# Sums of weights made by GpSimd in place of VectorE, for all units but the first two

## The diff under test

GpSimd makes the four sums of every fresh unit but units 0 and 1, with the same operations on the same blocks and the same waits, in its own order: steps 0 to 7 of `correct`, then the sums of unit 2, step 8, the sums of unit 3, and so on; then the twelve units of the second layer. VectorE keeps the sums of units 0 and 1. Before, VectorE's sums of unit u+1 stood in its program at the start of unit u.

```diff
-            for s in range(ALL_STEPS):
+            def correct(s):
                 z, done = s % 2, POOL_STEPS * s
...
+            def sum_weights(u):
+                z, f = u % 2, fresh_unit(u)
+                a11_, a21_ = w_raw[:, z, 0:2, 0:P], w_raw[:, z, 0:2, P:2 * P]
+                a12_, a22_ = w_raw[:, z, 2:4, 0:P], w_raw[:, z, 2:4, P:2 * P]
+                s1_, s2_, s3_, s4_ = [s_raw[:, z, n, :, :] for n in range(4)]
+                pool.wait_ge(w_loaded[z], 16 * (u // 2 + 1))
+                pool.wait_ge(w_lo_ready, 4 * (u - 2) + 3)
+                if fresh(u - 2):
+                    pool.wait_ge(s_spilled[z], 16 * s_spills(u - 2))
+                pool.wait_ge(s_raw_ready, 4 * f)
+                pool.tensor_tensor(s1_, a21_, a22_, ALU.add).then_inc(s_raw_ready, 1)
+                pool.tensor_tensor(s3_, a11_, a21_, ALU.subtract).then_inc(s_raw_ready, 1)
+                pool.wait_ge(s_raw_ready, 4 * f + 1)
+                pool.tensor_tensor(s2_, s1_, a11_, ALU.subtract).then_inc(s_raw_ready, 1)
+                pool.wait_ge(s_raw_ready, 4 * f + 3)
+                pool.tensor_tensor(s4_, a12_, s2_, ALU.subtract).then_inc(s_raw_ready, 1)
+
+            for s in range(LATE + 1):
+                correct(s)
+            for v in range(1, UNITS - 1):
+                sum_weights(v + 1)
+                if LATE + v < ALL_STEPS:
+                    correct(LATE + v)
+            for v in range(UNITS):
+                sum_weights(unit(TILES, v))
...
@@ VectorE
                     behind(v, 0)
-                    for n in range(4):
-                        sum_weights(u + 1, n)
                     behind(v, 1)
                     split_w(u + 1, 0)
```

More of the change, by code:

```diff
@@ L1694, in sum_weights @@
             def sum_weights(u, i):
-                if u >= ALL_UNITS or not fresh(u):
-                    return
                 z, f = u % 2, fresh_unit(u)
@@ L1703, in sum_weights @@
                     dve.wait_ge(w_loaded[z], 16 * (u // 2 + 1))
[L1704 to L1707, removed]
                 elif i >= 2:
```

## The program it belongs to

```python
kv  = einsum('bhsd,bhse->bhde', k, v)            # 4 batches, 8 heads, 576 positions, 64 wide
o   = einsum('bhsd,bhde->bhse', q, kv)
x   = o / sqrt(mean(o*o, -1) + 1e-6) * g_norm    # to 2304 tokens x 512
x   = ((x @ w_a) * (x @ w_b)) @ w_out            # 512 -> 1536 -> 512, all fp32
out = (sigmoid(x @ w_gate) * (x @ w_val)) @ w_out2
```

## Baseline

| | |
|---|---|
| time, median of 3 runs | 870.55 us (869.78 to 874.77) |
| the profiled execution's own time | 869.93 us |
| its span | 868.1 us |
| PE busy | 852.8 us (98%) |
| DVE busy | 663.4 us (76%) |
| ACT busy | 518.7 us (60%) |
| POOL busy | 13.8 us (2%) |
| DMA queue q1 | 190.28 MB, 65.0% of 16 engines' span |
| chain that ended last | PE 92%, DMA 3%, DVE 2%, issue 1%, SPq 1%, ACT 1% |

### Profiler output for the unedited kernel

How to read it: one execution, slowest core, us unless ns; L and a number is a source line. 1 busy time by engine, 2 the same in 40 slices (tenths; PEclk the granted TensorE clock), 3 DMA queues, 4 the chain that set the end, 5 groups by cost and what they waited for, 6 DMA issues and landing times.

```text
span 868.1 us, 17032 instructions
## 1 busy us (share of the span) xinstructions
PE 852.8 (98%) x6167; PEld 836.8 (96%) x6167; DVE 663.4 (76%) x1276; ACT 518.7 (60%) x1037; POOL 13.8 (2%) x54
## 2 busy tenths in 40 slices
PE   7999999999999999999999999999999999999998
PEld 4889989999999999999999999999999999999998
DVE  4878798855887895999986989895667885676673
ACT  5856665444666565766575565574656674656453
POOL 1100000000000000000000000000000000000000
PEclk9999999999999999999999999999999999999999
DMA  9783269894778881898982445785345685446286
GB/s 344 234 317 104 99 215 324 301 325 144 249 260 294 298 282 49 286 355 312 322 279 96 145 162 189 226 298 140 130 154 211 201 297 159 146 146 230 64 244 191
DMA packets 96519, 191.43 MB, mean 221 GB/s; under 512 B 6836, under 2 KB 47028, under 8 KB 96436
## 3 DMA queue, kind: packets, MB, share of 16 engines
q1 hardware_dynamic: 96356, 190.28, 65.0%
q10 hardware_dynamic: 80, 0.07, 0.0%
HBM read 147.85 MB, written 42.47 MB: 219 GB/s over the span
## 4 chain that ended last, share of the span: by engine, by line
PE 92%; DMA 3%; DVE 2%; issue 1%; SPq 1%; ACT 1%; POOL 0%; DVEq 0%; ACTq 0%; POOLq 0%
PE psum L1100 57%; PE psum L1190 16%; PE psum L1188 10%; PE psum L1136 5%; DMA wo<-wo_dram 2%; PE psum L962 1%; PE psum L1020 1%; PE psum L981 1%; DMA wo_dram<-wo 1%; PE psum L1044 1%; DMA q_in<-in_q_dram 1%; PE psum L1005 1%; SPq L682 0%; DVE normed L1666 0%; DVE w_lo L1746 0%
## 5 line engine op out<-in xcount | busy, mean ns | idle before, releaser
L1100 PE MATMUL psum<-x_hi,w_hi 128*128 128x384 f32 x1008 | 340.9, 338 | 0.4 <-ACT psum L1400 0.4
L1100 PE MATMUL psum<-x_hi,w_lo 128*128 128x384 f32 x1008 | 338.2, 336 | 0.0
L1100 PE MATMUL psum<-x_lo,w_hi 128*128 128x384 f32 x1008 | 337.8, 335 | 0.0
L1100 PEld LDWEIGHTS psum<-x_hi,w_hi 128*128 128x128 f32 x1008 | 189.3, 188 | 4.5 <-ACT psum L1400 1.3
L1100 PEld LDWEIGHTS psum<-x_lo,w_hi 128*128 128x128 f32 x1008 | 189.5, 188 | 0.0
L1100 PEld LDWEIGHTS psum<-x_hi,w_lo 128*128 128x128 f32 x1008 | 189.3, 188 | 0.0
L1451 ACT ACTIVATE h_parts<-h 128x384 fp32r<-128x384 f32 x188 | 96.8, 522 | 78.8 <-PE psum L1190 37.7
L1746 DVE TENSOR_TENSOR w_lo<-s_raw,w_hi 128x512 fp32r<-128x512 f32 x144 | 98.9, 688 | 52.5 <-ACT w_hi L1346 52.3
L1190 PE MATMUL psum<-wo,h_parts 128*128 128x256 f32 x1134 | 136.5, 283 | 0.0
L1190 PEld LDWEIGHTS psum<-wo,h_parts 128*128 128x128 f32 x1134 | 136.4, 192 | 0.0
L1746 DVE TENSOR_TENSOR w_lo<-w_raw,w_hi 128x512 fp32r<-128x512 f32 (+1 forms) x144 | 79.7, 553 | 64.9 <-ACT w_hi L1346 64.8
(11 more groups left out here) (103 smaller groups left out, 773.2 us busy)
## 6 DMA issues: line engine op xcount, KB each, us to landing
wo<-wo_sums_dram SPq DMA_DIRECT2D x60, 512.0 KB, 4.6
wo<-wo_dram SPq DMA_DIRECT2D x57, 512.0 KB, 5.4
s_raw<-s_dram SPq DMA_DIRECT2D x48, 512.0 KB, 5.1
s_dram<-s_raw SPq DMA_DIRECT2D x24, 512.0 KB, 3.5
wo_dram<-wo SPq DMA_DIRECT2D x24, 512.0 KB, 7.2
w_raw<-in_moe_w_a_dram SPq DMA_DIRECT2D x18, 512.0 KB, 3.9
w_raw<-in_moe_w_b_dram SPq DMA_DIRECT2D x18, 512.0 KB, 4.5
wo_sums_dram<-wo SPq DMA_DIRECT2D x9, 1024.0 KB, 7.9
```

The lines of the kernel that those rows point to most:

```text
L1100: last = pe.matmul(to[:, 0:HT], w[:, u % 2, at, c, :], xx[:, i, c, :], start=(OPENS[i] and c == 0 and n_pass == 0), stop=(c == 1 and n_pas ...
```

## Expected

TensorE was taken to bound the kernel where the change acts. 0.5 us won and 0.5 to 1 us lost at unit 2 summed to zero within a microsecond: 870.6 us, range 868.8 to 873.5 us.

## Measured

The edit hardly moved the run time (+0.41%).

The changed kernel takes 874.24 us (median of 20 runs, 871.91 to 876.37) against 870.24 us before, also in 20 runs. The ratio is 1.0041, with a 95% interval of 1.0033 to 1.0050: slower by 3.6 us by the ratio (the medians are 4.0 us apart). The profiled execution has a time of 874.68 us and a span of 872.5 us. The span is the time from the first to the last instruction in the profile.

A forecast was written before the change was run, and what follows sets the result against it.

The forecast's parts named there:

- late sums: At unit 2, ScalarE's split slips by 1 to 1.5 us; TensorE may stand still for 0.5 to 1 us.
- the sum is zero: Whole kernel: 0.5 us won and TensorE's 0.5 to 1 us standing still at unit 2 cancel, within a microsecond.
- The rival: 22 units: VectorE's instructions with two SBUF inputs stand still while GpSimd reads, 0.5 us lost a unit; 881 us, chance 5%.
- The other term of the sum: First layer, around 110 us: 0.5 us won of about 1.1 us TensorE idle time, by taking 37 us from VectorE.
- GpSimd's operation: One sum on 128x256 by GpSimd, for which no row existed: 0.5 to 0.8 us, 2 to 3.2 us a unit.
- the prediction took the sums to be hidden: Units other than unit 2: GpSimd's 2 to 3.2 us a unit lie behind over 7 us of TensorE.

## Afterwards

### Why the prediction was wrong: GpSimd's reads stop VectorE

The prediction was 870.6 us, within a range of 868.8 to 873.5 us; 874.24 us was measured, slower than before by 0.41% (0.33% to 0.50%).

**The main cause.** While GpSimd reads SBUF for a sum, VectorE's instructions that take two inputs from SBUF stand still, and some of them lie on the path to TensorE. With GpSimd making all the sums while ScalarE and VectorE waited for none of them, the kernel took 873.2 us; with GpSimd writing for about as long and reading nothing, it took 870.39 us on the same chip. So the reads cost 2.8 us; the rest is late sums (0.8 us in the chain of the changed kernel) and 0.4 us outside the span. In the changed kernel an instruction of VectorE on 128x16 elements, inv_rms, took 0.70 us in place of 0.18 us and ended 0.03 us after the sum that GpSimd was at; TensorE's wait behind it grew from 1.09 to 1.61 us. A split of weights took 1.17 us in place of 0.69 us, and the twelve units of the second layer's first tile took 0.55 us longer. The Trainium skill, "SBUF — State Buffer", section "Who interferes with whom", says that such an instruction contends with a GpSimd instruction that reads SBUF and not with one that only writes it; this case's traces agree, with 0.70 us beside a reading and 0.17 us beside a writing GpSimd.

**The step that failed: "the sum is zero".** The sum held 0.5 us won by a freer VectorE and 0.5 to 1 us lost by late sums. The standing still was put at nothing in it and left among the rivals, with a chance of 5% and a price of 881 us, by a loss of 0.5 us in every one of 22 units. The rival had the right mechanism for the standing still, but not for what it does to the end. VectorE did not run short: from 465 to 555 us, in the second layer's first tile, it was busy for 64.2 us, against 73.1 us before. TensorE waits only where a VectorE instruction that stands still is the last that it needs, and that cost about 3 us in all and not 11 us. In the chain of the changed kernel such places are three, around 112, 122 and 496 us, 1.5 us together. In the kernel whose sums nobody but the loads waited for they are five, the first two and three in the second layer of 0.5 us each, 2.4 us together of the 2.8 us. How many of the second layer's units are caught differed from kernel to kernel, with one trace of each.

**The other term of the sum, 0.5 us won by VectorE's relief of 37 us.** Nothing was won. With GpSimd only marking the sums as made, so that VectorE was rid of them and nothing was read, the kernel took 871.07 us against 869.71 us before, and TensorE's wait at 112 us was 1.09 us as before: the sums had not been in its way there, since before the change VectorE stood idle for 0.64 us just before inv_rms, until GpSimd's correction was made. Nor did VectorE keep the relief. In that kernel it was busy for 633.8 us, with the real sums for 651.9 us: 18 us were given back, and the profile counts the standing still as busy.

**GpSimd's operation, estimated at 0.5 to 0.8 us.** Right for a sum that is let alone: the seven sums that met no VectorE instruction with two inputs from SBUF took 0.73 to 0.75 us, 1.8 times VectorE's 0.42 us. In the mean it took 0.82 to 0.94 us, as GpSimd is held up by VectorE too: all 45 of the 88 sums that took over 0.77 us met such an instruction.

**Late sums.** Right in kind and about in size at unit 2, the first whose sums moved: ScalarE's split slipped from 50.22 to 51.45 us, the copy of the transposed queries behind it from 51.32 to 51.98 us, TensorE waited 0.55 us, and the chain was 0.43 us longer there. The same happened a second time at 84 us, for another 0.40 us, where the prediction took the sums to be hidden: GpSimd first makes a correction step, until 81.93 us, and only then the sums. Together 0.8 us by the chain. With fills that come even later but read nothing the kernel took 871.98 us, against 870.39 us where only the loads wait for them, on two chips.

**What is not settled.** About 0.4 us of the loss lies outside the span, as told at the end. The load that TensorE meets around 180 us took 6.78 us before and 7.99 us after the change, and 7.83 us in the kernel with fills that nobody but the loads waits for; but the execution that was profiled there took 873.49 us, 3.1 us over that kernel's median. With one trace of each kernel it stays open whether the change has a part in that load. A way to keep GpSimd off VectorE's tight instructions was not found: with the sums of two units held until inv_rms was made, inv_rms took 0.15 to 0.18 us again, but splits behind it took up to 1.08 us and the kernel 874.67 us.

### What to carry to other kernels

Before elementwise work moves from VectorE to GpSimd, look which of VectorE's instructions read two operands from SBUF while GpSimd would run, and count what they stand still (here about 0.5 us behind a GpSimd sum of 0.74 us) for each of them that TensorE waits for. An instruction with one input in PSUM was not held up here. That VectorE has less to do does not help while TensorE is the bound, and the busy time after the change hides the standing still, so compare the time of one instruction by shape and not the shares. An engine that works in order also passes lateness on: ask what stands behind the instruction that waits.

### What the runs showed of the hardware that was not expected

The measured time exceeds the span of the same execution by 1.8 us in the kernel before and by 2.2 us in the changed one (medians; 869.93 - 868.1 = 1.83 us and 874.68 - 872.5 = 2.18 us in the profiled executions). It was 2.2 us in every kernel in which GpSimd still has instructions in the second layer, even the eight-element marks (2.11 to 2.25 us over all their executions), and 1.8 us where its work ends in the first (1.75 to 1.88 us). The 0.4 us are a tenth of the loss; what they are spent on was not tried.

A memset by GpSimd, with 128x768 elements in 0.74 us, left VectorE's instructions as they were (inv_rms at most 0.18 us in 15 of 15), though it held GpSimd as long as a sum did. With sums in its place 6 of the 15 took 0.67 to 0.70 us.
